# A two-layer feed-forward block by Strassen's scheme behind an attention kernel

## The diff under test

Both layers work in passes of 768 tokens (two tiles of 384) and in slots that hold two chunks of 128 hidden features. The first matrix of a slot is a product of 2 x 2 blocks, computed by seven block multiplications on sums and differences of weight blocks and of token blocks in place of eight. Each of the seven has 2 x 3 products of 384 columns. They share four PSUM banks: ScalarE copies four intermediate banks to SBUF (snapshot), and VectorE adds snapshot and bank into the four results in SBUF (join). In the second layer a slot has two such units, gate and value. The second matrix is multiplied in groups of two slots: eight sets of twelve products, each into one of three banks in turn, and VectorE adds each set onto X in SBUF (keep), which frees the bank. Four sets belong to a slot, two in the middle of its seven multiplications and two behind (in the second layer one and one for each unit), with a lag of two slots. In each layer's first pass the weight sums and their two parts are made and stored in DRAM; later passes load them from there. The token sums and their parts are made once for each pass.

The core of the diff:

```diff
+    return t * NT
...
+PRODUCTS = ((0, 0, True), (1, 1, True), (2, 3, True), (0, 4, False), (3, 2, True), (2, 6, False), (0, 5, False))
+SNAPSHOTS = ((0, 0), (2, 2), (0, 3), (3, 4))
+JOINS = ((0, 1, 1), (2, 2, 5), (3, 0, 6), (1, 0, 6))
+POOL_LOWS = (0, 1, 2, 3, 4)
...
+    def product(self, pe, v, i):
+        bank, op, first = PRODUCTS[i]
+        if i == 0:
+            if v > 0:
+                pe.wait_ge(self.joined, 4 * v)
+            if self.made(v) is None:
+                pe.wait_ge(self.up_in[v % 2], 16 * (self.loaded_before(v) + 1))
+        if self.made(v) is not None and i in (0, 2, 4):
+            pe.wait_ge(self.unit_lows, 3 * self.made(v) + (1, None, 3, None, 3)[i])
+        r = self.pass_of(v)
+        if v == self.first_unit(r):
+            self.wait_tokens(pe, r, i)
+        if i in (3, 5, 6):
+            pe.wait_ge(self.snapped, 4 * v + {3: 1, 5: 2, 6: 3}[i])
+        out = self.up_banks[bank][:, 0:NT]
+        for k in range(HALF):
+            for low_weight, low_token in ((0, 0), (0, 1), (1, 0)):
+                last = self.nc.tensor.matmul(out, self.weight(v, low_weight, op, k), self.tokens[:, i, low_token, k, :],
+                                             start=first and k == low_weight == low_token == 0,
+                                             stop=k == HALF - 1 and low_weight == 1, skip_group_check=not first)
+        last.then_inc(self.multiplied, 1)
+    def snapshot(self, act, v, i):
+        bank, position = SNAPSHOTS[i]
+        act.wait_ge(self.multiplied, 7 * v + position + 1)
+        act.activation(self.snaps[i], self.up_banks[bank][:, 0:NT], ACT.Copy).then_inc(self.snapped, 1)
+    def join(self, dve, v, i, out):
+        snap, bank, position = JOINS[i]
+        dve.wait_ge(self.multiplied, 7 * v + position + 1)
+        dve.wait_ge(self.snapped, 4 * v + snap + 1)
+        dve.tensor_tensor(out, self.snaps[snap], self.up_banks[bank][:, 0:NT], ALU.add).then_inc(self.joined, 1)
+    def down_set(self, pe, s, bank=None):
+        group, d, t = s // SETS, s % SETS // 2, s % 2
+        u = s // 4
+        if s % 4 == 0:
+            pe.wait_ge(self.g_low, 8 * (group + 1))
+            if self.down_made(u) is not None:
+                pe.wait_ge(self.down_lows, self.down_made(u) + 1)
+            else:
+                pe.wait_ge(self.down_in[u % 2], 16 * (self.down_loaded_before(u) + 1))
+        if s >= 3:
+            pe.wait_ge(self.kept, s - 2)
+        elif s == 0:
+            pe.wait_ge(self.att.mixed_copied, PAIRS * 2)
+        out = self.down_banks[s % 3][:, 0:NT]
+        at = d % HALF * P
+        for c in range(4):
+            high, low = (self.down_ring[u % 2][:, part, c, at:at + P] for part in range(2))
+            gh, gl = (g[:, group % 2, c, t, :] for g in (self.gh, self.gl))
+            self.nc.tensor.matmul(out, high, gh, start=c == 0, stop=False)
+            self.nc.tensor.matmul(out, high, gl, start=False, stop=False)
+            last = self.nc.tensor.matmul(out, low, gh, start=False, stop=c == 3)
+        last.then_inc(self.set_done, 1)
+    def keep(self, dve, s):
+        group, d, t = s // SETS, s % SETS // 2, s % 2
+        r, place = divmod(group, NF1 // 2) if group < GROUPS1 else divmod(group - GROUPS1, NF2 // 2)
+        out = self.X3[:, d, self.columns(r, t)]
+        ps = self.down_banks[s % 3][:, 0:NT]
+        dve.wait_ge(self.set_done, s + 1)
+        if place == 0:
+            dve.tensor_copy(out, ps).then_inc(self.kept, 1)
+        else:
+            dve.wait_ge(self.kept, s - SETS + 1)
+            dve.tensor_tensor(out, out, ps, ALU.add).then_inc(self.kept, 1)
...
+    def part(self, g, q, i):
+        return g[:, q // 2 % 2, q % 2 * 2 + i // 2, i % 2, :]
+    def high(self, act, q, i):
+        act.wait_ge(self.g_ready, 4 * q + i + 1)
+        if q >= 4:
+            act.wait_ge(self.set_done, SETS * (q // 2 - 1))
+        elif q == 0 and i == 0:
+            act.wait_ge(self.att.mixed_ready, PAIRS * 2)
+        act.activation(self.part(self.gh, q, i), self.h[i], ACT.Copy).then_inc(self.g_high, 1)
+    def low(self, pool, q, i):
+        pool.wait_ge(self.g_high, 4 * q + i + 1)
+        pool.tensor_tensor(self.part(self.gl, q, i), self.h[i], self.part(self.gh, q, i).bitcast(F32), ALU.subtract
+                           ).then_inc(self.g_low, 1)
...
+        def sets(q, part):
+            for s in range(4 * (q - 2), 4 * (q - 1))[part]:
+                if s >= 0:
+                    ff.down_set(pe, s)
+        for q in range(SLOTS):
+            for v in ff.units_of(q):
+                early, late = (slice(0, 2), slice(2, 4)) if q < SLOTS1 else (slice(v % 2 * 2, v % 2 * 2 + 1), slice(v % 2 * 2 + 1, v % 2 * 2 + 2))
+                for i in range(3) if v > 0 else ():
+                    ff.product(pe, v, i)
+                sets(q, early)
+                for i in range(3, 7) if v > 0 else ():
+                    ff.product(pe, v, i)
+                if v == ff.units_of(q)[0]:
+                    if norm_due(q, 2) is not None:
+                        norm.means(pe, norm_due(q, 2), NT)
+                    if norm_due(q, 3) is not None:
+                        norm.spread(pe, norm_due(q, 3), NT)
+                sets(q, late)
+        for q in (SLOTS, SLOTS + 1):
+            sets(q, slice(0, 4))
...
+        def turn(q, i):
+            act.wait_ge(ff.joined, 4 * q + i + 1)
+            act.activation(turns[i], h[i], ACT.Copy, bias=0.25, scale=float(1 / (2 * np.pi))).then_inc(ff.turned, 1)
+        def cosine(q, i):
+            act.wait_ge(ff.clamped, 4 * q + i + 1)
+            act.activation(angle[i], angle[i], ACT.Sin, bias=ff.quarter[:, :]).then_inc(ff.cosined, 1)
...
+        def first_layer(q):
+            r = next_pass(q)
+            if q > 0:
+                ff.high(act, q - 1, 3)
+                ff.snapshot(act, q, 0)
+            turn(q, 0)
+            for i in (1, 2, 3) if q > 0 else ():
+                ff.snapshot(act, q, i)
+            if q == 0:
+                ff.unit_high(act, 1, 2)
+            cosine(q, 0)
+            ff.high(act, q, 0)
+            if r is not None:
+                ff.token_high(act, r, 0)
+                ff.token_high(act, r, 1)
+            turn(q, 1)
+            turn(q, 2)
+            turn(q, 3)
+            if r is not None:
+                for i in (2, 3, 4):
+                    ff.token_high(act, r, i)
+            cosine(q, 1)
+            cosine(q, 2)
+            weight_highs(q + 2 if q > 0 else None, q - 1)
+            ff.high(act, q, 1)
+            cosine(q, 3)
+            if r is not None:
+                for i in (5, 6):
+                    ff.token_high(act, r, i)
+            ff.high(act, q, 2)
...
+        def join_first(q, i):
+            if q > 0:
+                dve.wait_ge(ff.g_low, 4 * (q - 1) + i + 1)
+            ff.join(dve, q, i, h[i])
+        def keep(s):
+            if s >= 0:
+                ff.keep(dve, s)
...
+        def first_layer(q):
+            back = 4 * (q - 2)
+            keep(back - 1)
+            join_first(q, 0)
+            if q == 0:
+                unit_sums(1)
+            rough(q, 0)
+            fine(q, 0)
+            clamp(q, 0)
+            if q > 0:
+                unit_sums(q + 2)
+            multiply(q, 0)
+            for i in (1, 2, 3):
+                join_first(q, i)
+            if q == 0:
+                ff.att.keep_mixed(dve, PAIRS - 1, 0)
+                ff.att.keep_mixed(dve, PAIRS - 1, 1, ff.att.mixed_end)
+            rough(q, 1)
+            rough(q, 2)
+            fine(q, 1)
+            fine(q, 2)
+            clamp(q, 1)
+            clamp(q, 2)
+            keep(back)
+            rough(q, 3)
+            multiply(q, 1)
+            fine(q, 3)
+            multiply(q, 2)
+            clamp(q, 3)
+            keep(back + 1)
+            normalise(q)
+            keep(back + 2)
+            multiply(q, 3)
+            if next_pass(q) is not None:
+                for i in (5, 6):
+                    ff.token_low(dve, next_pass(q), i)
...
+        def second_layer(q):
+            back = 4 * (q - 2)
+            gate, val = ff.units_of(q)
+            keep(back - 1)
+            unit_sums(gate + 2)
+            for i in range(4):
+                dve.wait_ge(ff.g_low, 4 * (q - 1) + i + 1)
+                ff.join(dve, gate, i, h[i])
+            normalise(q)
+            keep(back)
+            keep(back + 1)
+            for i in range(4):
+                ff.join(dve, val, i, angle[i])
+            unit_sums(val + 2)
+            for i in range(4):
+                dve.wait_ge(ff.joined, 4 * val + i + 1)
+                dve.wait_ge(ff.silued, 4 * (q - SLOTS1) + i + 1)
+                dve.tensor_tensor(h[i], h[i], angle[i], ALU.mult).then_inc(ff.g_ready, 1)
+            keep(back + 2)
+            if next_pass(q) is not None:
+                for i in (5, 6):
+                    ff.token_low(dve, next_pass(q), i)
...
+        def first_layer(q):
+            if q > 0:
```

(139 more changed lines are left out.)

898 lines of the change are left out of this document (369 added, 529 removed).

## The program it belongs to

```python
def _moe_ref(x, w_in, w_out) -> np.ndarray:
    h = x @ w_in
    g = h * np.cos(h)
    return (g @ w_out).astype(np.float32)
...
def _moe2_ref(x, w_gate, w_val, w_out, rms_g) -> np.ndarray:
    rms = np.sqrt(np.mean(x * x, axis=-1, keepdims=True) + 1e-06)
    xn = x / rms * rms_g
    g = xn @ w_gate
    silu = g * (1.0 / (1.0 + np.exp(-g)))
    val = xn @ w_val
    return (silu * val @ w_out).astype(np.float32)
```

## Where the time went without the edit

| | |
|---|---|
| median of 3 runs | 1181.39 us (1180.58 to 1182.5) |
| profiled execution, span | 1179.7 us |
| PE busy | 1153.5 us, 98% of the span |
| DVE busy | 678.6 us, 58% |
| ACT busy | 478.3 us, 41% |
| POOL busy | 476.0 us, 40% |
| PE's share of the chain that ended last | 92% |

### One profiled run, no edit

One profiled execution on the slowest core, in us unless ns is written; L12 is line 12 of the kernel. 1 busy time (PEld: TensorE's weight loads), 2 busy tenths in 40 slices (PEclk: granted clock), 3 DMA queues, 4 the chain that ended last, 5 costly groups with the idle time before them and its releaser, 6 DMA issues.

```text
span 1179.7 us, 19155 instructions
## 1 busy us (share of the span) xinstructions
PE 1153.5 (98%) x6654; PEld 974.4 (83%) x6654; DVE 678.6 (58%) x1455; ACT 478.3 (41%) x955; POOL 476.0 (40%) x469
## 2 busy tenths in 40 slices
PE   5889999999999999999999999999999999999998
PEld 2367777777778888888899999888888888899998
DVE  7988888888979986676677787543200200200201
ACT  7967778787833333333333333111111111111111
POOL 0057777777775443243252352752111111111111
PEclk9989999999999999999999999999999999999999
DMA  7834435362223200000000010331000000000000
GB/s 235 279 104 139 153 108 167 102 192 71 69 81 99 80 1 1 1 0 0 0 1 1 2 45 27 101 88 36 36 1 1 36 0 0 8 29 1 28 1 27
DMA packets 46169, 69.34 MB, mean 59 GB/s; under 512 B 3840, under 2 KB 25504, under 8 KB 46112
## 3 DMA queue, kind: packets, MB, share of 16 engines
q1 hardware_dynamic: 46112, 68.61, 18.7%
HBM read 53.26 MB, written 15.34 MB: 58 GB/s over the span
## 4 chain that ended last, share of the span: by engine, by line
PE 92%; DVE 1%; issue 0%; POOL 0%; POOLq 0%; DVEq 0%
PE banks L884 14%; PE banks L886 14%; PE banks L885 14%; PE bank L884 10%; PE bank L886 10%; PE bank L885 10%; PE banks L557 7%; PE bank L599 6%; PE bank L583 5%; PE bank L605 2%; PE bank L579 1%; DVE probs L704 1%; PE banks L952 0%; DVE x_low L877 0%; DVE X L1469 0%
## 5 line engine op out<-in xcount | busy, mean ns | idle before, releaser
L1493 DVE TENSOR_TENSOR X<-X,banks 128x512 f32<-128x512 f32 (+1 forms) x60 | 38.0, 633 | 292.7 <-PE banks L886 292.7
L884 PE MATMUL banks<-x_high,w_high_rest 128*128 128x512 f32 (+1 forms) x560 | 206.3, 368 | 0.0
L886 PE MATMUL banks<-x_high,w_low_rest 128*128 128x512 f32 (+1 forms) x560 | 205.6, 367 | 0.0
L885 PE MATMUL banks<-x_low,w_high_rest 128*128 128x512 f32 (+1 forms) x560 | 205.6, 367 | 0.0
L1515 POOL TENSOR_TENSOR product<-X,product 128x512 fp32r<-128x512 f32 (+1 forms) x59 | 69.8, 1183 | 336.2 <-ACT product L1452 336.2
L1284 POOL TENSOR_TENSOR product<-raw_qk,product 128x512 fp32r<-128x512 f32 (+1 forms) x80 | 96.9, 1211 | 226.5 <-ACT product L1157 226.5
L884 PE MATMUL bank<-product,w_high_rest 128*128 128x512 f32 (+1 forms) x400 | 147.1, 368 | 0.0
L886 PE MATMUL bank<-product,w_low_rest 128*128 128x512 f32 (+1 forms) x400 | 146.9, 367 | 0.0
L885 PE MATMUL bank<-product,w_high_rest 128*128 128x512 f32 (+1 forms) x400 | 146.8, 367 | 0.0
L704 DVE CUSTOM_DVE_ANT_0 probs<-banks,bias 128x576 f32<-128x576 f32 (+1 forms) x160 | 119.5, 748 | 16.0 <-PE banks L557 8.1
L652 ACT ACTIVATE probs<-probs,by_row 128x576 f32<-128x576 f32 (+1 forms) x160 | 123.3, 771 | 10.7 <-DVE by_row L704 9.5
(11 more groups left out here) (119 smaller groups left out, 2362.6 us busy)
## 6 DMA issues: line engine op xcount, KB each, us to landing
raw_qk<-in_qk SPq DMA_DIRECT2D x30, 576.0 KB, 3.8
bias_scratch<-bias_stage SPq DMA_DIRECT2D x36, 288.0 KB, 3.4
bias<-bias_scratch SPq DMA_DIRECT2D x32, 288.0 KB, 3.4
w_raw<-in_w_out SPq DMA_DIRECT2D x28, 256.0 KB, 2.6
values<-in_v SPq DMA_DIRECT2D x16, 320.0 KB, 4.0
w_raw<-in_w_in SPq DMA_DIRECT2D x16, 256.0 KB, 2.9
w_raw<-in_w_gate SPq DMA_DIRECT2D x12, 256.0 KB, 3.3
w_raw<-in_w_val SPq DMA_DIRECT2D x12, 256.0 KB, 3.3
```

The source lines that it names most:

```text
L884: nc.tensor.matmul(out, high, x_high, start=start, stop=False)
L885: nc.tensor.matmul(out, high, x_low, start=False, stop=False)
L886: return nc.tensor.matmul(out, low, x_high, start=False, stop=stop)
```

## Measured

The kernel now needs 21.2% more time.

The changed kernel takes 1432.4 us (1428.9 to 1433.0, 4 runs) where the kernel before takes 1181.0: ratio 1.212, 95% interval 1.210 to 1.214, which is 251 us slower. The forecast was slower, 1258 us with a range up to 1300; the direction held, the size did not.

The account below looks back on a forecast made before the run. TensorE was to save 52 us of products but wait on VectorE's keeps and GpSimd's low parts: -52 + 77 + 15 + 12 + 25 = +77 us on 1181.0, so 1258 us, range 1205 to 1300.

Parts of the forecast that it names:

- the two waits on order: Both layers: TensorE's sets wait for the keep's bank, 77 us, and for the last low part, 15 and 12 us.
- The saving of 52 us: Both feed-forward layers on TensorE: 4536 products of 384 columns take 782 us where 834 us were needed, 52 us less.
- the start: Start, one of the estimates for the rest: 5 us more.
- The set that waits for the bank that the keep frees: First layer, a slot's fourth set: waits for VectorE's late keep, some 3.5 us in each of 22 slots, 77 us.
- The first set of every second slot, which waits for the last low part: First layer: 1.3 us more, twelve times, 15 us; second layer's group: under 2 us, nine times, 12 us.
- The weights prepared in the first pass: First pass: splitting the weights costs 10 us, an estimate within the 25 us for the rest.
- The other side: Both layers: VectorE's steps shorter or earlier, so TensorE stays the bound, about 1145 us; chance of faster 0.11.

## Afterwards

### Why the prediction was right in direction and wrong in size

The main cause of the 251 us is that TensorE, which had worked without a gap in both layers, stood still for 214 us in them and ran 486 products at the lower clock around those waits (68 us), for a saving of 52 us. Two things made it wait: the order of the work in a slot, and the preparation of the weights in each layer's first pass. With all sets of the second product put behind the seven block multiplications the kernel took 1324.5 us, 108 less; with the preparation of all weights beyond the first two units left out as well (its products are then of wrong weights) 1199.4 us, another 125 less. The last 18 us are what these two causes do not explain.

So what failed in the forecast is the size of its waits: it had 104 us for the two waits on order and 10 for the preparation, where taking them out gave 108 and 125, and nothing for the lower clock, which is part of both.

**The saving of 52 us** was counted right: 4536 products of 384 columns were found, and where TensorE did not wait (three slots in a row, with the first layer's sets behind the multiplications) a slot of 90 products took 15.6 us, 0.173 us each. The layers started 6 us later (329.1 us, not 323.0), where the forecast had 5 us for the start. Just ahead of it, between 310 and 325 us, TensorE waits four times, 3.7 us in all, for attention's row sums from VectorE, and the kernel before has no such wait there; the likely reason is the preparation for the first slots, which stands between them in VectorE's order, and no run left it out.

**The set that waits for the bank that the keep frees** was forecast at 77 us, 3.5 us in each of 22 slots. The trace has 22 such waits, 58.3 us together. The mechanism was right and the price was not: 19 of them took 1.2 to 2.0 us (34 us together), and three, each in the last slot of a pass, took 6.6 to 10.6 (24 us), which the forecast did not have; that the total came near is in part luck.

**The first set of every second slot, which waits for the last low part**, was forecast at 15 us in the first layer and 12 in the second. Measured were 88.9 us in 19 waits: 52 us in the first layer and 37 in the second. This is one step that failed: it was priced for a steady slot and added up as if each slot were one. The second layer's steady slots do wait 1.4 us, but the first passes, where the weights are prepared, have 41 of the 88.9 us in six waits, and in slots with token sums and norm work GpSimd did 5.2 us of these between the third and the last low part, and TensorE waited 5 us. Both waits hang on one chain: with only the keep made earlier, the keep waits fell to 4.3 us, the low-part waits rose to 135.0, and the kernel gained 10 us. With only the norm work and token sums moved ahead, the low-part waits fell to 64.6 us, the keep waits rose to 96.2, and the kernel lost 23 us. With only the first layer's sets moved behind the multiplications it gained 98 us, to 1334.6.

**The weights prepared in the first pass** were an estimate of 10 us. This was the largest error: with that preparation left out and nothing else changed the kernel took 1311.2 us, 121 us less. The forecast gave this work a lump sum and followed no chain for it. By the kernel's order a unit's raw weights, which have one buffer, are loaded only when the last unit's low parts are done, behind a store in the same queue; VectorE waits for them, up to 14.9 us at a time and 62.9 us in the second layer's first pass, ahead of the joins that free TensorE's banks. That pass took 216 us, and 144 without preparation. Part of this is order: with the sets already behind, the sums put behind the joins and the load ahead of the store took the pass from 213.6 to 193.4 us, and three more changes of order to 167.2. What is left, 24 us against this pass with the sets behind and no preparation (142.8), stays open.

**The clock** was not in the sum, though products at the lower clock cost 68 us, nearly as much as the whole forecast of +77. Where four waits of 4 to 5 us were filled with 108 needless products, the kernel got 9.5 us faster. The Trainium skill, page "TensorE: Matmul & The Clock Gate", section "Part 1: The HAM clock gate", says that the lower level is the default and that activity releases it; the traces here agree, with products 0.32 us apart behind a wait of 5.11 us and 0.17 us apart where the same stretch was filled.

**The other side**, TensorE the bound at about 1145 us, did not come near: even with the sets behind and the preparation left out it was 1199.4 us, 1.6% above the kernel before. The best kernel with all its work, with the sets behind and the steps of the preparation reordered, took 1253.3 us. Waits, clock, the later start and the saving make 214 + 68 + 6 - 52 = 236 of the 251 us; 15 are not attributed by these sums.

### What to carry to other kernels

When the bound engine has no gap, a change that saves a few per cent of its work must add almost no wait: price every new wait at its own time and again at the lower clock behind it. Follow in-order queues, not busy shares: VectorE was 75% busy in slots that ran at TensorE's pace, and the same work in another order cost 98 us. Price the unusual slots (first pass, norm, change of pass) by their chains: here 17 steady slots of 42 lost 31 us together against 0.172 us a product, and the others more than eight times that.

### What was not expected of the hardware

Work moved on GpSimd into its own idle time made the kernel 23 us slower, because VectorE's steps beside it stretched (two fine steps, with two SBUF inputs, 2.44 us, not 1.01). And useless products on TensorE made a kernel faster by 9.5 us. A wait of about 2 us was followed by the lower clock in some slots and not in others.
